# The opening of a three-layer kernel with its loads and its five engine queues in another order

### What does this kernel compute?

```python
# attention: 4 x 8 heads x 576 x 64, window of 128 keys
scores = scale * q @ k.T + bias            # bias: -slope * distance
scores = where(0 <= pos_q - pos_k < 128, scores, -1e9)
attn = exp(scores - max); attn = attn / (sum(attn) + 1e-9)
x = attn @ v                               # -> 2304 x 512
# layer 1
h = x @ w_in                               # 512 -> 1024
sm = exp(h - max(h)); sm = sm / (sum(sm) + 1e-9)
solu = h * sm
ln = (solu - mean) / sqrt(var + 1e-6) * g_ln
x = ln @ w_out                             # 1024 -> 512
# layer 2
out = (silu(x @ w_gate) * (x @ w_val)) @ w_out2   # 512 -> 1536 -> 512
```

### What does the change do?

The table of constants is stored with the query mask first and loaded in two parts with a semaphore each: the mask (128 columns) between the two groups' operands of tile 0, the rest behind them. The operands of tile 1 are loaded ahead of all weight pieces. The openings of the load queue and of the four engines are written in a new order; the instructions in them are the same but for the number of `keep_warm` matmuls (18 instead of 17) and GpSimd's two waits for `probs_ready` ahead of `put_positions`. The steps after the opening are as before.

```diff
--- before.py
+++ after.py
@@ -68,7 +68,7 @@
 WO_SUMS = {O_B11: 1, O_T3: 2, O_T2: 4, O_N4: 4, O_B21: 4, O_T1: 3, O_B22: 3}
 
 
-C_IDENT, C_OWNQ, C_OWNK, C_PREVK, C_KEYS = 0, 128, 256, 384, 512
+C_OWNQ, C_IDENT, C_OWNK, C_PREVK, C_KEYS = 0, 128, 256, 384, 512
 C_POWER = C_KEYS + 2 * P
 E_Q, E_K, E_NONE, E_SLOTS = (0, 13), (4, 9), 8, 17
 C_COLS = C_POWER + 1
@@ -181,7 +181,7 @@
             c, j = ORDER[n]
             return st_odd[PAIRS.index(n) % 2] if c % 2 else st_even[j]
 
-        const_in, gain_in = sem("const_in"), sem("gain_in")
+        mask_in, const_in, gain_in = sem("mask_in"), sem("const_in"), sem("gain_in")
         stage_in = [sem(f"stage_in{n}") for n in range(STAGES)]
         early_in = [[sem(f"early_in{n}{g}") for g in range(2)] for n in range(2)]
         qk_in = [sem(f"qk_in{n}") for n in range(2)]
@@ -346,30 +346,32 @@
 
             def opening():
                 load_early(0, 0)
-                sp.dma_start(const[:, :], const_d).then_inc(const_in, 16)
+                sp.dma_start(const[:, 0:C_IDENT], const_d[:, 0:C_IDENT]).then_inc(mask_in, 16)
                 load_early(0, 1)
+                sp.dma_start(const[:, C_IDENT:C_COLS], const_d[:, C_IDENT:C_COLS]).then_inc(const_in, 16)
+                load_early(1, 0)
+                load_early(1, 1)
                 load_piece(0)
-                load_early(1, 0)
                 load_piece(1)
-                load_early(1, 1)
+                load_v(0, 0)
                 load_piece(2)
                 load_piece(3)
-                load_v(0, 0)
+                load_early(2, 0)
+                load_early(2, 1)
+                sp.dma_start(gain[:, :], gain_d).then_inc(gain_in, 16)
+                load_piece(4)
                 for g in range(2):
                     load_last_k(g)
-                sp.dma_start(gain[:, :], gain_d).then_inc(gain_in, 16)
-                load_early(2, 0)
-                load_early(2, 1)
-                load_piece(4)
                 load_v(1, 1)
-                for n in range(5, A_PIECES):
-                    load_piece(n)
+                load_piece(5)
                 load_early(3, 0)
-                load_qk(4, 0)
+                load_piece(6)
+                load_piece(7)
                 load_early(3, 1)
                 load_v(2, 0)
+                load_qk(4, 0)
+                load_v(3, 1)
                 load_qk(4, 1)
-                load_v(3, 1)
                 for g in range(2):
                     load_qk(5, g)
 
@@ -703,41 +705,40 @@
                 keep_warm(8)
                 early_scores(0, 0)
                 early_scores(0, 1)
-                keep_warm(3)
                 early_scores(1, 0)
-                keep_warm(3)
+                early_scores(1, 1)
                 pe.wait_ge(const_in, 16)
                 transpose_probs(0, 0)
-                early_scores(1, 1)
+                keep_warm(5)
                 transpose_probs(0, 1)
-                keep_warm(2)
-                early_scores(2, 0)
-                keep_warm(1)
+                keep_warm(5)
                 pe.wait_ge(zeroed, 1)
                 attend(0, 0)
+                early_scores(2, 0)
+                pe.wait_ge(selected, 4)
+                hidden(0, 0, 0, range(0, 1))
                 transpose_probs(1, 0)
-                pe.wait_ge(selected, 4)
-                hidden(0, 0, 0, range(0, 2))
+                hidden(0, 0, 0, range(1, CM))
+                hidden(0, 1, 0)
+                transpose_probs(1, 1)
                 early_scores(2, 1)
-                hidden(0, 0, 0, range(2, CM))
-                transpose_probs(1, 1)
-                hidden(0, 1, 0)
                 attend(1, 1)
                 early_scores(3, 0)
                 transpose_probs(2, 0)
                 hidden(1, 0, 1)
                 hidden(1, 1, 1)
                 transpose_probs(2, 1)
-                transpose_ln(0, 0, 0)
                 early_scores(3, 1)
                 attend(2, 0)
-                transpose_ln(0, 1, 0)
+                transpose_ln(0, 0, 0)
                 transpose_probs(3, 0)
                 hidden(2, 0, 0)
+                transpose_ln(0, 1, 0)
+                hidden(2, 1, 0, range(0, 2))
+                transpose_probs(3, 1)
                 transpose_ln(1, 0, 1)
-                hidden(2, 1, 0)
+                hidden(2, 1, 0, range(2, CM))
                 transpose_ln(1, 1, 1)
-                transpose_probs(3, 1)
 
             run(pe, step, 1, opening)
 
@@ -982,37 +983,37 @@
                 piece(0)
                 copy_prev(1, 0, 1)
                 piece(1)
-                exp_scores(1, 0)
                 piece(2)
                 copy_prev(1, 1, 1)
                 piece(3)
+                exp_scores(1, 0)
                 x_hi_part(0, 0)
+                exp_scores(1, 1)
+                piece(4)
                 copy_prev(2, 0, 0)
-                exp_scores(1, 1)
+                piece(5)
+                exp_scores(2, 0)
                 split_last_k(0)
-                exp_scores(2, 0)
-                piece(4)
                 copy_prev(2, 1, 0)
-                piece(5)
                 exp_hidden(0, 0)
                 x_hi_part(1, 1)
                 exp_scores(2, 1)
-                split_last_k(1)
                 copy_prev(3, 0, 1)
-                split_qk(4, 0, 0)
-                normalise(0, 0)
+                piece(6)
+                piece(7)
                 exp_scores(3, 0)
                 exp_hidden(1, 1)
+                copy_prev(3, 1, 1)
+                normalise(0, 0)
+                x_hi_part(2, 0)
+                split_last_k(1)
+                exp_scores(3, 1)
                 ln_hi(0, 0, 0, 0)
-                x_hi_part(2, 0)
-                piece(6)
+                split_qk(4, 0, 0)
                 ln_hi(0, 1, 0, 0)
-                copy_prev(3, 1, 1)
+                normalise(1, 1)
+                ln_hi(1, 0, 1, 0)
                 split_qk(4, 1, 0)
-                normalise(1, 1)
-                exp_scores(3, 1)
-                ln_hi(1, 0, 1, 0)
-                piece(7)
                 ln_hi(1, 1, 1, 0)
                 exp_hidden(2, 0)
 
@@ -1276,59 +1277,60 @@
 
             def opening():
                 nc.vector.memset(solu[:, 0, 0:P], 0.0).then_inc(warm_set, 1)
-                dve.wait_ge(const_in, 16)
+                dve.wait_ge(mask_in, 16)
                 select_own(0, 0, 0)
                 find_max(0, 0)
                 select_own(0, 1, 0)
                 find_max(0, 1)
                 invert_sums(0, 0)
                 invert_sums(0, 1)
+                dve.wait_ge(const_in, 16)
+                unfold(0, 0)
                 select_own(1, 0, 1)
+                unfold(0, 1)
                 find_max(1, 0)
-                unfold(0, 0)
-                unfold(0, 1)
-                invert_sums(1, 0)
                 piece(1)
                 select_own(1, 1, 1)
                 find_max(1, 1)
+                invert_sums(1, 0)
                 x_lo_part(0, 0)
+                piece(2)
+                unfold(1, 0)
+                invert_sums(1, 1)
                 select_own(2, 0, 0)
+                max_hidden(0, 0, 0)
                 find_max(2, 0)
-                piece(2)
-                invert_sums(1, 1)
-                unfold(1, 0)
+                unfold(1, 1)
+                max_hidden(0, 1, 0)
                 invert_sums(2, 0)
-                unfold(1, 1)
-                max_hidden(0, 0, 0)
                 select_own(2, 1, 0)
-                max_hidden(0, 1, 0)
                 find_max(2, 1)
                 make_solu(0, 0)
                 x_lo_part(1, 1)
                 find_stats(0, 0)
+                invert_sums(2, 1)
+                select_own(3, 0, 1)
+                find_max(3, 0)
+                unfold(2, 0)
+                max_hidden(1, 0, 1)
                 scale_variance(0, 0)
-                select_own(3, 0, 1)
-                invert_sums(2, 1)
-                find_max(3, 0)
-                max_hidden(1, 0, 1)
-                unfold(2, 0)
                 max_hidden(1, 1, 1)
                 unfold(2, 1)
                 invert_sums(3, 0)
                 make_solu(1, 1)
-                ln_lo(0, 0, 0, 0)
+                select_own(3, 1, 1)
+                find_max(3, 1)
                 x_lo_part(2, 0)
                 find_stats(1, 1)
                 scale_variance(1, 1)
-                select_own(3, 1, 1)
+                ln_lo(0, 0, 0, 0)
+                invert_sums(3, 1)
+                unfold(3, 0)
                 ln_lo(0, 1, 0, 0)
-                find_max(3, 1)
-                unfold(3, 0)
                 max_hidden(2, 0, 0)
-                invert_sums(3, 1)
                 ln_lo(1, 0, 1, 0)
+                unfold(3, 1)
                 max_hidden(2, 1, 0)
-                unfold(3, 1)
                 ln_lo(1, 1, 1, 0)
                 make_solu(2, 0)
 
@@ -1538,26 +1540,28 @@
                 nc.gpsimd.memset(v[:, 1, :], 0.0).then_inc(zeroed, 1)
```

(18 more changed lines are left out.)

### What did one profiled run look like?

How to read it: one execution, slowest core, us unless ns; L and a number is a source line. 1 busy time by engine, 2 the same in 40 slices (tenths; PEclk the granted TensorE clock), 3 DMA queues, 4 the chain that set the end, 5 groups by cost and what they waited for, 6 DMA issues and landing times.

```text
span 726.7 us, 13264 instructions
## 1 busy us (share of the span) xinstructions
PE 713.6 (98%) x4750; PEld 684.2 (94%) x4750; DVE 479.4 (66%) x851; ACT 413.9 (57%) x847; POOL 385.0 (53%) x398
## 2 busy tenths in 40 slices
PE   7989999999999999999999999999999999999998
PEld 6778999999999999999999999999999999999998
DVE  3788777777777777666885556555556599764651
ACT  5888777777777777475534433444433388255340
POOL 3566544445545444874939958849576926400000
PEclk9999999999999999999999999999999999999999
DMA  9642353433434423034223252334336656795822
GB/s 334 237 139 102 117 182 136 139 125 118 128 118 124 146 75 116 15 116 145 77 106 133 84 175 70 134 113 152 106 106 239 226 202 235 242 406 187 283 77 88
DMA packets 49340, 109.92 MB, mean 151 GB/s; under 512 B 3984, under 2 KB 30352, under 8 KB 49296
## 3 DMA queue, kind: packets, MB, share of 16 engines
q1 hardware_dynamic: 49296, 109.33, 43.5%
HBM read 75.11 MB, written 34.21 MB: 150 GB/s over the span
## 4 chain that ended last, share of the span: by engine, by line
PE 94%; DVE 3%; ACT 1%; issue 1%; DMA 1%; SPq 0%; DVEq 0%
PE banks L618 34%; PE banks L779 18%; PE banks L604 14%; PE banks L577 13%; PE banks L563 5%; PE banks L590 2%; PE banks L549 2%; PE banks L541 2%; PE banks L540 2%; PE banks L527 1%; DMA early<-in_first 1%; DVE xs_lo L1183 1%; ACT fold L824 0%; DVE wo_lo L1199 0%; DVE lot_lo L1206 0%
## 5 line engine op out<-in xcount | busy, mean ns | idle before, releaser
L618 PE MATMUL banks<-xs_hi,w_hi 128*128 128x384 f32 x504 | 169.2, 336 | 1.3 <-DVE v_sum L1221 0.8
L618 PE MATMUL banks<-xs_hi,w_lo 128*128 128x384 f32 x504 | 168.6, 335 | 0.0
L618 PE MATMUL banks<-xs_lo,w_hi 128*128 128x384 f32 x504 | 168.6, 335 | 0.0
L618 PEld LDWEIGHTS banks<-xs_hi,w_hi 128*128 128x128 f32 x504 | 94.7, 188 | 2.6 <-DVE v_sum L1221 1.1
L618 PEld LDWEIGHTS banks<-xs_lo,w_hi 128*128 128x128 f32 x504 | 94.7, 188 | 0.0
L618 PEld LDWEIGHTS banks<-xs_hi,w_lo 128*128 128x128 f32 x504 | 94.7, 188 | 0.0
L604 PE MATMUL banks<-lnt_hi,wout_hi 128*128 (+1 forms) x288 | 85.6, 297 | 0.0
L779 PE MATMUL banks<-lot_hi,wo_hi 128*128 128x384 f32 x252 | 84.3, 335 | 0.0
L779 PE MATMUL banks<-lot_hi,wo_lo 128*128 128x384 f32 x252 | 84.3, 335 | 0.0
L779 PE MATMUL banks<-lot_lo,wo_hi 128*128 128x384 f32 x252 | 84.3, 334 | 0.0
L797 ACT ACTIVATE g_sum<-banks 128x384 f32<-128x384 f32 x84 | 41.1, 490 | 71.0 <-PE banks L618 55.9
(11 more groups left out here) (100 smaller groups left out, 1720.2 us busy)
## 6 DMA issues: line engine op xcount, KB each, us to landing
lot_raw<-unit_scratch SPq DMA_DIRECT2D x63, 384.0 KB, 4.7
qk_raw<-in_qk SPq DMA_DIRECT2D x28, 768.0 KB, 4.4
unit_scratch<-st_sums SPq DMA_DIRECT2D x18, 576.0 KB, 4.4
unit_scratch<-st_even SPq DMA_DIRECT2D x18, 384.0 KB, 2.5
unit_scratch<-st_odd SPq DMA_DIRECT2D x18, 384.0 KB, 3.2
w_raw<-in_wb SPq DMA_DIRECT2D x12, 512.0 KB, 4.7
v<-in_v SPq DMA_DIRECT2D x18, 256.0 KB, 2.6
x_scratch<-x_out SPq DMA_DIRECT2D x18, 256.0 KB, 2.8
```

The lines of the kernel that those rows point to most:

```text
L618: last = mm(ps[n % 2], w_of[l][:, k * P:(k + 1) * P], x_of[r][:, k * HALF:(k + 1) * HALF], start=start and k == 0 and i == 0, stop=k == 1 ...
```

### How long did it take before?

| | before |
|---|---|
| median of 3 runs | 728.86 us (728.62 to 729.89) |
| profiled execution, its own time | 728.48 us |
| its span in the trace | 726.7 us |
| TensorE (PE) busy | 713.6 us, 98% |
| VectorE (DVE) busy | 479.4 us, 66% |
| ScalarE (ACT) busy | 413.9 us, 57% |
| GpSimd (POOL) busy | 385.0 us, 53% |
| chain that ended last, PE's share | 94% |
| granted TensorE clock | 1.00 |

### What did the forecast say?

Tile 0's chain was taken to bound the kernel up to the first hidden product, TensorE from about 54 us. Gains of 2.7 and 2.0 us less 1.3 us of new stalls took 728.86 to 725.5 us, range 723.5 to 728.6.

### Did it help?

The edit saved 0.5% of the run time.

The changed kernel took 726.32 us in the median (725.96 to 726.93, 6 runs) and the kernel before 729.96 us beside it (728.62 to 731.54, 6 runs). The ratio is 0.995, with a 95% interval of 0.9934 to 0.9966: 3.64 us or 0.5% faster. The profiled executions differ by less: their own times are 728.48 and 726.93 us, their spans 726.7 and 725.1 us. That gap between 3.64 and 1.55 us is half of what has to be explained: the profiled execution of before took 1.48 us less than before's median, and that of the changed kernel, its slowest of six, 0.61 us more than its own. A second thing to see is the scatter: the runs of before reach over 2.9 us, those of the changed kernel over 1.0 us.

A forecast was written before the change was run, and what follows sets the result against it.

The forecast's parts named there:

- The constants moved away from tile 0's second operands: Opening loads: about 330 KB of constants leave the front of tile 0's second-half operands, 0.8 us at 391 GB/s.
- Tile 2's scores ahead of the attend hold x back: PE's opening: scores put behind the attend, x copied at about 21 us, first hidden product 2.7 us earlier, at 22.3 us.
- Behind it the matmuls are the same: PE from first hidden product to steady tiles: matmuls unchanged, about 30.1 us of the 32.8 us.
- 2.0 us come back from the wait for the normalisation: PE's 2.04 us stall behind tile 1's normalisation: mostly goes as a late weight piece and two ScalarE splits move, up to 2 us.
- 1.3 us of new stalls: Middle of the opening: ScalarE, busy 4.94 of 5 us, has the same work in less time, costing about 1.3 us.
- The sum starts from 728.86 us: Whole kernel: 2.7 + 2.0 - 1.3 = 3.4 us taken off 728.86 us, giving 725.5 us.
- The other side: Opening: four weight pieces land late, hidden starts no sooner, later stalls grow 2 us, 731 us; chance of slower 0.10.

### Why the prediction came out right in its number, and in what it was wrong

The forecast was 725.5 us, 3.4 us faster, with 0.73 on faster; 726.32 us and 3.64 us were measured. The direction and the part of the kernel were right, and PE did start the products with `w_in` (the hidden products) sooner and lose its wait for tile 1's normalisation. But that wait did not go for the reason forecast, and the sum agreed by luck: two of its terms were too large, and a term of 1.2 us or more was not in it.

The main cause of the measured outcome has two parts, and nearly all of both lies in the new order of the engines' queues. With the new queues and the old loads the kernel took 727.07 us against 729.91 for before; with the new loads and the old queues it took 732.41 us.

- **About 2.05 us: an earlier end of PE's opening, at full clock.** Runs of before at clock 1.000 took 728.70 us where the changed kernel took 726.65 us on the same chip; the new queues alone gave 1.63 us of this. In a profile of the changed kernel from that chip the first hidden product starts 1.65 us earlier (23.39 instead of 25.04 us) and the steady tiles, that is the first scores of tile 4, 1.92 us earlier (55.89 instead of 57.81 us). Putting tile 1's first layer-norm transposes back ahead of tile 2's second hidden product, the one place undone, brought a wait of 1.81 us back and cost 1.2 us. The change's own move of these transposes, made alone in the kernel before, brought nothing at full clock, 728.57 us. So the transposes' place pays only together with the other queues; which of their moves it needs, and what makes the rest of the 2.05 us, was not tried.
- **About 1.2 us on that chip: the clock no longer falls.** The kernel before had two PE waits of 1.96 and 2.04 us, at 16.6 and 51.7 us. From execution to execution, the granted clock falls to 1.2 GHz for some microseconds behind none, one or both of them; over three chips its runs stand accordingly at 728.63, 730.05 and 731.44 us (13, 30 and 12 of 55), 1.4 us per fall. That the runs at 730.05 us had one fall and those at 731.44 us two is read from their mean clock; a fall itself was seen in the traces of two kernels with the same first wait. The chips differ: on one of them all 13 runs of before had a fall, on the two others 15 of 23 and 14 of 19, so that the medians of before lie about 1.8, 1.2 and 1.6 us above its level at full clock. The changed kernel keeps 1.000 or 0.999 in 12 of 12 runs. With both waits of the kernel before filled by 8 warming matmuls each, and nothing on the chain moved, all 8 runs kept the clock and the median was 728.48 us against 730.06 us. That is this part of the gain, produced alone. The changed kernel does some of this filling itself: its transposes at the first wait start at 16.25 instead of 18.54 us, and five `keep_warm` calls run for 1.28 us in the 1.71 us before them, where 0.43 us of waiting is left. Whether the shorter gap would keep the clock without these calls was not tried.

In the first comparison, where 3.64 us were measured, the same level of before at full clock (728.63 us) splits them into 2.31 and 1.33 us.

Step by step:

- *The constants moved away from tile 0's second operands are worth 0.8 us, 330 KB at 391 GB/s.* The runs show nothing of this term. The wait for these operands ended at 7.89 us instead of 8.07 in the first pair of profiles, but over all profiles it ended at 7.88 to 8.33 us in six with the old loads and at 7.89 to 8.24 us in five with the new ones. 391 GB/s is the rate of all transfers in flight, not of the one waited for, and the change put the rest of the constants and 1 MB of tile 1's operands right behind it; that they took up what was freed is the likely reason, and was not tried. All the new loads together are worth 0.4 us beside the new queues.
- *Tile 2's scores ahead of the attend hold x back; putting them behind brings the first hidden product forward by 2.7 us.* The mechanism was seen and the size too large: 1.98 and 1.65 us in the two profiles, with x copied at 20.62 and 20.95 us where 21 was forecast. The missing 0.7 us of the first profile are on VectorE. A 128x4 addition that takes 0.17 us elsewhere takes 0.94 us there, until GpSimd's subtraction ends at 22.14 us, and the low part of x, due at 21.6, starts at 22.30 us. But the step's weight was wrong: with tile 2's scores put back in front of the attend, the first hidden product started at 23.75 us and the time stayed at 726.66 us. These 0.4 to 0.7 us of an earlier start were taken up later, in waits for ScalarE and VectorE.
- *Behind it the matmuls are the same, and 2.0 us come back from the wait for the normalisation, less 1.3 us of new stalls.* In the first profile the stretch from the first hidden product to the steady tiles grew from 32.77 to 33.43 us; in a second profile of the changed kernel it shrank to 32.50. The net gain is -0.7 to +0.3 us, not +0.7. PE's waits in it did shrink about as forecast, from 2.44 us to 2.03 and 1.42 us: the wait of 2.04 us went, but waits of 0.79 and 1.24 us (in the second profile others, of 0.33 and 1.09) came instead. The matmuls were not the same, though: one set of transposes, 0.44 us, moved in behind the first hidden product, and all but the waits grew from 30.33 to 31.40 and 31.08 us. And the long wait went for another reason than the two splits moved out of ScalarE's way: ScalarE starts this normalisation at 52.66 and 52.06 us after the change and at 52.46 us before, and with PE's order alone undone the wait was 1.81 us. It is PE that now has other work in front of these transposes. That ScalarE, busy 4.94 of 5 us, would limit this part was right.
- *The sum starts from 728.86 us.* This is the step that failed most: the cost of the clock was put at nothing. The rows came from an execution at full clock, 728.48 us, and the waits were priced at their own length. Each of the two was dearer than that by 1.4 us whenever the clock fell behind it, as it did behind one or both in 42 of 55 runs, and the three times of before (728.62 to 729.89 us) already reached over 1.3 us. The page's row of the clock showed 9 in every slice, which only says that this one execution had no fall.
- *The other side: the weight pieces land late and hidden starts no sooner, 731 us.* A piece did land late, with ScalarE idle for 1.92 us before 27.95 us (0.59 us before 26.96 us in the second profile), and PE's wait of 0.79 us at 34 us comes behind it; in the second profile that wait is absent and the steady tiles begin 0.60 us sooner, so it costs no more than that. The real way to the other side was in the combination: the new loads with the old queues gave 732.41 us.

### What carries over to other kernels?

Price a wait of the matmul engine of about 2 us twice: at its length, and at what the clock takes behind it in some executions; look at each run's mean clock beside its time, and group the runs by it before comparing medians. Idle time of that kind can be filled with dummy matmuls at no cost, if the fill is no longer than the wait (in waits of 1.96 and 2.04 us, 8 of them, 1.95 us, won 1.6 us; 14, 3.29 us, won nothing). When several in-order queues are reordered together, an earlier start on one engine counts only as far as the next waits on the others let it: undo one move in the finished order rather than make it alone in the old one, and ask of every number at what clock it was taken. A wait that disappears from an engine may have gone because its own queue has other work there now: look at when the awaited instruction starts, before and after.

### What did the runs show of the hardware?

- The granted clock fell behind PE waits of 1.95, 1.96 and 3.26 us where traces caught it, to 0.66 over a stretch of 5 us, and each fall cost 1.4 us in the kernel before. It did not fall behind a wait of 1.81 us in six runs, nor in 13 of 55 runs of before with its waits of 1.96 and 2.04 us. The length of the wait alone does not decide it, and the same binary differs from run to run. The Trainium skill, "TensorE: Matmul & The Clock Gate", Part 1, says that the clock has two levels set by PE's recent activity and that the monitor does not start with the kernel, so that the same kernel varies between runs; these runs agree in that the same kernel varies (728.63, 730.05 or 731.44 us); that the monitor's start is the reason, no run here shows.
- A `keep_warm` call, a product of two f32 tiles, is recorded twice: 14 calls as x28 in 3.29 us, 8 as x16 in 1.95 us. So are the scores of f32 tiles (4 calls, x8), but not the transposes of f32 tiles (4 calls, x4).
- The operands of tile 0's second half landed at 7.88 to 8.33 us in eleven profiles, whether 394 KB of constants stood in front of them or 66 KB.
- VectorE and GpSimd held each other up in the changed kernel. GpSimd's subtraction of a weight piece took 3.25 us instead of 2.38 while VectorE subtracted another from 18.71 to 19.93 us, and VectorE's addition at 21.23 us ended with it:

```profile
18.71 1.22 DVE L1176 TENSOR_TENSOR win_lo<-stage,win_hi 128x1024 fp32r<-128x1024 f32 x1
...
18.89 3.25 POOL L1464 TENSOR_TENSOR win_lo<-stage,win_hi 128x1024 fp32r<-128x1024 f32 x1 [0.96 <-ACT win_hi L798]
...
21.23 0.94 DVE L1114 TENSOR_SCALAR pden<-psumrow 128x4 f32<-128x4 f32 x1
```

  The Trainium skill, "SBUF — State Buffer", section "SBUF: two separate sides", says that the two engines share one pair of ports, for VectorE instructions of certain forms, as an exclusive lock, held for the whole instruction. The three lines fit it (18.89 + 3.25 = 22.14 us, and 21.23 + 0.94 = 22.17 us), and the second profile has the same (21.56 + 0.94 us against 19.23 + 3.24 us); the reduction in between, at 20.62 us, took its usual 0.69 us. No run here took away the overlap alone.
